# ScalarE issues the moves of y's last head pair, and the first products are reordered

## The diff under test

The opening is put in another order. w_out2 and the first two groups of w3 come in five pieces, one semaphore each, and the first two groups are multiplied in turns; 20 products stand ahead of the first visit, three of the last group are put behind the first `h_block`, and `W3_AT` changes. In units 0 and 1 the scores of levels 2 and 3 go to another pair of PSUM banks, so that levels 2 and 3 need not wait for the masking of levels 0 and 1. The loads are reordered, `split_x(1)` is put before the late part of the last early visit, and in the tiles ScalarE does a new visit ahead of the late part of the one before. The six moves per unit leave SyncE: ScalarE issues them on its own queue, right behind the copies of y and ahead of the next copies of q and k, once all three semaphore steps of those copies are in.

```diff
 EARLY = 2 * VISITS + 3
-W3_FIRST = 2 * F2
-W3_AT = [0, 4, 4, 2, 4, 5, 5, 5, 2, 3, 3, 3, 2]
+W3_PAIR = 2 * F2
+W3_FIRST = W3_PAIR + 4
+W3_LAST = 3
+W3_PIECES = [(0, 1), (1, 2), (2, 4), (4, 6), (6, 8)]
+W3_AT = [0, 3, 3, 2, 4, 4, 4, 4, 2, 3, 3, 4, 2]
 SPLIT_S = {5: 0, 7: 1, 9: 2, 11: 3}
...
     g_lo = [at(f"g_lo{n}", [P, TOK], F32R)[0] for n in range(RING)]
-    w3_sb = [at(f"w3_sb{r}", [P, F2, P], where=g_at + 4 * F2 * P * r)[0] for r in range(RING)]
+    w3_sb = [at(f"w3_sb{r}", [P, F2, P], where=g_at + 4 * F2 * P * (0, 3, 1)[r])[0] for r in range(RING)]
     x2_out, x2_out_at = at("x2_out", [P, DK, TOK])
...
+        def score_banks(u, l):
+            return more if u < 2 and l // 2 == 1 else sc
         def score_tile(l):
...
-            def move_last_pair(u):
-                sp.wait_ge(s_yc, 3 * u + 1)
-                for h in (1, 0):
-                    if h == 0:
-                        sp.wait_ge(s_yc, 3 * (u + 1))
-                    for k in range(DK):
-                        sp.dma_start(x_rows(u, slice(LANE * h + HD, LANE * (h + 1)), k),
-                                     y3[LANE * h + X3 * k:LANE * h + X3 * (k + 1), :]).then_inc(s_x3, 16)
             def store_x2(i):
...
-            w2_flat = w_out2_sb[:, :, :].rearrange("p a b -> p (a b)")
-            w3_flat = w3_sb[0][:, :, :].rearrange("p k m -> p (k m)")
-            def load_w_out2(n):
-                at = slice(2 * DM * n, 2 * DM * (n + 1))
-                sp.dma_start(w2_flat[:, at], w_out2[:, at]).then_inc(s_w2[n], 16)
-            sp.dma_start(w3_flat[:, 0:F2 * P // 2], w3t[0, :, 0:F2 * P // 2]).then_inc(s_w3_first, 16)
-            load_w_out2(0)
-            load_w_out2(1)
-            sp.dma_start(w3_flat[:, F2 * P // 2:], w3t[0, :, F2 * P // 2:]).then_inc(s_w3[0], 16)
-            load_w_out2(2)
-            load_w_out2(3)
-            load_w3(1)
+            for n, (k0, k1) in enumerate(W3_PIECES):
+                for m in range(2):
+                    sp.dma_start(w3_sb[m][:, k0:k1, :].rearrange("p k m -> p (k m)"), w3t[m, :, P * k0:P * k1])\
+                      .then_inc(s_first_w[n], 16)
+                sp.dma_start(w_out2_sb[:, k0:k1, :].rearrange("p a b -> p (a b)"), w_out2[:, DM * k0:DM * k1])\
+                  .then_inc(s_first_w[n], 16)
             sp.dma_start(kb_sb[0:ROWS, 0, :], kb[0, :, 0:WIDTH]).then_inc(s_k0, 16)
+            sp.dma_start(kb_sb[0:ROWS, 1, :], kb[0, :, WIDTH:2 * WIDTH]).then_inc(s_kb, 16)
             load_q(0)
-            sp.dma_start(kb_sb[0:ROWS, 1, :], kb[0, :, WIDTH:2 * WIDTH]).then_inc(s_kb, 16)
+            load_w3(2)
             sp.dma_start(masks_sb[:, :, :].rearrange("p a b -> p (a b)"), masks).then_inc(s_masks, 16)
             load_v_low(0)
-            load_w3(2)
             sp.dma_start(ident[:, :], identity).then_inc(s_const, 16)
...
             load_first(0)
+            load_w3(3)
             load_kb(1)
...
             load_q(1)
-            load_w3(3)
             sp.wait_ge(s_pv, 4)
...
             load_q(2)
-            move_last_pair(0)
             store_wp(1)
...
             sp.wait_ge(s_pv, LEVELS + 4)
+            load_w_in(2)
+            store_wp(3)
+            sp.wait_ge(s_tr, 4)
             load_v_low(2)
-            store_wp(3)
-            load_w_in(2)
             load_w3(7)
...
             load_w_out(1)
-            store_wp(5)
-            move_last_pair(1)
             load_kb(3)
             load_q(3)
+            store_wp(5)
             load_w_in(3)
             store_wp(6)
+            load_w_out(2)
             store_wp(7)
...
                     store_x2(i - 1)
-                else:
-                    load_w_out(2)
                 load_v_low(u + 1)
...
                     load_q(u + 2)
-                move_last_pair(u)
                 for b in range(2, NB):
...
                     load_kb(u + 3)
-                move_last_pair(u + 1)
                 if u + 2 < UNITS:
...
                 pe.wait_ge(s_kr, LEVELS * u + l)
-                if l % 2 == 0:
-                    pe.wait_ge(s_mask, LEVELS * u + l)
+                if l % 2 == 0 and (u >= 2 or l == 4):
+                    pe.wait_ge(s_mask, LEVELS * u + (2 if u < 2 else l))
+            banks = score_banks(u, l)
             for c2 in range(BLOCKS // 2):
...
                             kk = kw[l % 2][lane(h), HALF * j:HALF * (j + 1)]
-                        mm = pe.matmul(sc[HALF * par:HALF * (par + 1), h, at],
+                        mm = pe.matmul(banks[HALF * par:HALF * (par + 1), h, at],
                                        kk, halves(l, q_at(u, l)[lane(h), cols(j)], 1), start=True, stop=True)
...
             def w3_product(m, kk):
-                if m == 0:
-                    if kk == 0:
-                        pe.wait_ge(s_w3_first, 16)
-                    if kk == F2 // 2:
-                        pe.wait_ge(s_w3[0], 16)
-                    if kk % 2 == 0:
-                        pe.wait_ge(s_w2[kk // 2], 16)
+                if m < 2:
+                    if kk in [piece[0] for piece in W3_PIECES] and m == 0:
+                        n = [piece[0] for piece in W3_PIECES].index(kk)
+                        pe.wait_ge(s_first_w[n], 48)
                 elif kk == 0:
-                    pe.wait_ge(s_w3[m % RING], 16 * (m // RING + 1))
-                    if m >= 2:
-                        pe.wait_ge(s_wpc, m - 1)
+                    pe.wait_ge(s_w3[m % RING], 16 * ((m - 2) // RING + 1))
+                    pe.wait_ge(s_wpc, m - 1)
                 mm = pe.matmul(wp_bank[m % 2][:, 0:DM], w3_sb[m % RING][:, kk, :], w_out2_sb[:, kk, :],
...
-            for n in range(W3_FIRST):
+            for kk in range(F2):
+                w3_product(0, kk)
+                w3_product(1, kk)
+            for n in range(W3_PAIR, W3_FIRST):
                 w3_product(*divmod(n, F2))
...
                 done += W3_AT[s]
-            for n in range(done, F2 * F2):
+            for n in range(done, F2 * F2 - W3_LAST):
                 w3_product(*divmod(n, F2))
...
                     h_block(i, f)
+                    if i == 0 and f == 0:
+                        for kk in range(F2 - W3_LAST, F2):
+                            w3_product(F2 - 1, kk)
                     for u, k in visits_in(i, f):
...
             both = masks_sb[:, l, :].unsqueeze(1).unsqueeze(1).to_broadcast([P, 2, BLOCKS // 2, HALF])
-            src = sc[:, :, slot(l):slot(l) + SLOT].rearrange("p h (c s) -> p h c s", s=HALF)
+            src = score_banks(u, l)[:, :, slot(l):slot(l) + SLOT].rearrange("p h (c s) -> p h c s", s=HALF)
             dve.copy_predicated(score_tile(l), both, src).then_inc(s_mask, 1)
...
                 q_right(dve, u, 2 * k - 1)
+                if u < 2:
+                    q_right(dve, u, 2 * k)
                 masked_scores(dve, u, 2 * k - 2)
...
             if k == 1 or k == 2:
-                q_right(dve, u, 2 * k)
+                if u >= 2:
+                    q_right(dve, u, 2 * k)
                 masked_scores(dve, u, 2 * k - 1)
...
                 attention_dve(dve, s // VISITS, s % VISITS)
+                if s == EARLY - 1:
+                    split_x(1)
                 attention_dve_late(dve, s // VISITS, s % VISITS)
...
                     split_x(0)
-            split_x(1)
...
             ins.then_inc(s_yc, 1)
+            act.wait_ge(s_yc, 3 * (u + 1))
+            for h in (1, 0):
+                for k in range(DK):
+                    act.dma_start(x_rows(u, slice(LANE * h + HD, LANE * (h + 1)), k),
+                                  y3[LANE * h + X3 * k:LANE * h + X3 * (k + 1), :]).then_inc(s_x3, 16)
...
                 attention_act(act, s // VISITS, s % VISITS)
+                if s == EARLY - 1:
+                    split_x(1)
                 attention_act_late(act, s // VISITS, s % VISITS)
...
                     split_x(0)
-            split_x(1)
-            for m in range(copied, F2):
+            for m in range(copied, F2 - 1):
                 copy_wp(m)
...
                     g_high(F1 * i + f)
+                    if i == 0 and f == 0:
+                        copy_wp(F2 - 1)
+                    for u, k in visits_in(i, f):
+                        attention_act(act, u, k)
                     for u, k in visits_before(i, f):
                         attention_act_late(act, u, k)
-                    for u, k in visits_in(i, f):
-                        attention_act(act, u, k)
                     if i and f == LAG - 1:
```

More of the change, by code:

```diff
@@ L190, in build @@
         s_wclo = sem("wc_lo_written")
-        s_w2 = [sem(f"w_out2_loaded{r}") for r in range(F2 // 2)]
-        s_w3_first = sem("first_w3_half_loaded")
+        s_first_w = [sem(f"w_out2_and_first_w3_loaded{r}") for r in range(len(W3_PIECES))]
         s_w3 = [sem(f"w3_loaded{r}") for r in range(RING)]
```

## The computation

```python
# q, k, v, alpha: (4, 8, 768, 48)
for t in range(S):
    state = alpha[:, :, t, :, None] * state + np.einsum('bhd,bhe->bhde', k[:, :, t], v[:, :, t])
    y[:, :, t] = np.einsum('bhd,bhde->bhe', q[:, :, t], state)
x = y.transpose(0, 2, 1, 3).reshape(3072, 384)
h = x @ moe_w_in                                      # 384 x 2048
g = np.maximum(h, 0.0) + moe_alpha * np.minimum(h, 0.0)
x = g @ moe_w_out                                     # 2048 x 384
out = ((x @ w1) * (x @ w2)) @ w3 @ w_out              # w3: 1024 x 1024, w_out: 1024 x 384
```

## The kernel as it stood

| what | before |
|---|---|
| time, median of three runs | 874.59 us |
| the profiled execution's own time | 871.72 us |
| its span | 869.7 us |
| TensorE busy | 849.2 us (98%) |
| VectorE, ScalarE, GpSimd busy | 405.7, 288.3, 279.4 us |
| TensorE busy from 0 to 22, 22 to 44, 44 to 66, 66 to 88 and 88 to 110 us | 15.08, 18.54, 20.91, 18.10, 21.07 us |
| TensorE busy from 132 to 440 us | 308.00 of 308 us |

### One profiled run, no edit

One profiled execution on the slowest core, in us unless ns is written; L12 is line 12 of the kernel. 1 busy time (PEld: TensorE's weight loads), 2 busy tenths in 40 slices (PEclk: granted clock), 3 DMA queues, 4 the chain that ended last, 5 costly groups with the idle time before them and its releaser, 6 DMA issues.

```text
span 869.7 us, 21806 instructions
## 1 busy us (share of the span) xinstructions
PE 849.2 (98%) x9328; PEld 687.5 (79%) x9328; DVE 405.7 (47%) x584; ACT 288.3 (33%) x515; POOL 279.4 (32%) x272
## 2 busy tenths in 40 slices
PE   6898999999999999999999999999999999999998
PEld 4565788888888888888888888878888888888886
DVE  1565888655555555565655356423232222313221
ACT  2454444433334233423343234222222222222212
POOL 2653656555555555464544223300000000000000
PEclk9999999999999999999999999999999999999999
DMA  8785444332214221512220043020201001020000
GB/s 252 251 281 165 137 135 128 106 117 71 91 51 144 75 84 38 159 48 85 64 76 3 5 127 118 10 72 2 73 1 36 37 6 68 0 73 1 37 1 36
DMA packets 26943, 70.95 MB, mean 82 GB/s; under 512 B 4016, under 2 KB 7792, under 8 KB 25616
## 3 DMA queue, kind: packets, MB, share of 16 engines
q1 hardware_dynamic: 26848, 69.56, 25.5%
HBM read 57.36 MB, written 11.01 MB: 79 GB/s over the span
## 4 chain that ended last, share of the span: by engine, by line
PE 93%; DMA 2%; DVE 2%; ACT 1%; issue 1%; SPq 1%; POOL 1%; ACTq 0%; DVEq 0%; POOLq 0%
PE bank L291 15%; PE bank L292 15%; PE bank L293 15%; PE more_score_banks L291 8%; PE more_score_banks L292 7%; PE more_score_banks L293 7%; PE score_banks L596 4%; PE bank L615 4%; PE score_banks L292 4%; PE score_banks L293 4%; PE score_banks L291 4%; PE bank L708 3%; DMA k_and_decay<-k_and_decay_columns 1%; PE bank L660 1%; PE score_banks L640 1%; PE score_banks L627 1%
## 5 line engine op out<-in xcount | busy, mean ns | idle before, releaser
L1065 POOL TENSOR_TENSOR g_lo<-g,g_hi 128x512 fp32r<-128x512 f32 x96 | 128.2, 1336 | 205.3 <-ACT g_hi L1194 205.0
L1194 ACT CAST g_hi<-g 128x512 fp32r<-128x512 f32 x96 | 59.6, 621 | 297.9 <-DVE g L953 297.9
L951 DVE TENSOR_SCALAR g<-bank,alpha_sb 128x512 f32<-128x512 f32 x96 | 72.0, 750 | 181.6 <-PE bank L293 180.4
L994 DVE TENSOR_TENSOR ab<-a_sb,bank 128x512 f32<-128x512 f32 x48 | 33.0, 688 | 186.3 <-PE bank L293 126.3
L291 PE MATMUL bank<-x_hi,w_in_hi 128*128 128x512 f32 x288 | 112.9, 392 | 1.6 <-DVE g L953 1.6
L292 PE MATMUL bank<-x_lo,w_in_hi 128*128 128x512 f32 x288 | 112.2, 389 | 0.0
L293 PE MATMUL bank<-x_hi,w_in_lo 128*128 128x512 f32 x288 | 112.0, 389 | 0.0
L1013 POOL TENSOR_TENSOR k_decayed<-k_decayed,products 112x512 f32<-112x512 f32 x60 | 74.4, 1240 | 63.8 <-PE score_banks L596 59.7
L291 PE MATMUL more_score_banks<-g_hi,w_out_hi 128*128 128x512 f32 x192 | 80.2, 418 | 0.0
L292 PE MATMUL more_score_banks<-g_lo,w_out_hi 128*128 128x512 f32 x192 | 75.3, 392 | 0.0
L293 PE MATMUL more_score_banks<-g_hi,w_out_lo 128*128 128x512 f32 x192 | 75.0, 390 | 0.0
(11 more groups left out here) (101 smaller groups left out, 1578.3 us busy)
## 6 DMA issues: line engine op xcount, KB each, us to landing
k_and_decay<-k_and_decay_columns SPq DMA_DIRECT2D x11, 896.0 KB, 6.2
v_sets_sb<-v_sets SPq DMA_DIRECT2D x12, 768.0 KB, 4.7
q<-q_columns SPq DMA_DIRECT2D x12, 448.0 KB, 6.3
v_sets_sb<-v_sets SPq DMA_DIRECT2D x12, 384.0 KB, 4.1
v_rows_sb<-v_rows SPq DMA_DIRECT2D x12, 384.0 KB, 3.7
first_mlp_out<-x_out SPq DMA_DIRECT2D x18, 256.0 KB, 2.4
x_lo<-first_mlp_out SPq DMA_DIRECT2D x6, 768.0 KB, 4.8
out<-out_sb SPq DMA_DIRECT2D x18, 256.0 KB, 2.2
```

Source lines behind the costliest of these rows:

```text
L951: dve.tensor_scalar(t, h_bank[:, :], 0.0, alpha_sb[:, f:f + 1], ALU.min, ALU.mult).then_inc(s_neg, 1)
L994: dve.tensor_tensor(ab[f % 2][:, :], a_sb[f % 2][:, :], b_bank[f % 2], ALU.mult).then_inc(s_ab, 1)
L1065: pool.tensor_tensor(g_lo[n % RING][:, :], g[n % 2][:, :], g_hi[n % RING][:, :].bitcast(F32), ALU.subtract).then_inc(s_glo, 1)
L1194: act.copy(g_hi[n % RING][:, :], g[n % 2][:, :]).then_inc(s_ghi, 1)
```

## Forecast, written ahead of the run

TensorE, busy without a gap from 132 to 440 us, could win only opening idle time: about 8 us gained against some 6 lost to moves, about 2 net, 3.5 with freer SyncE and short waits; 871.0 us predicted, 865.5 to 877.0.

## Measured

Change in run time: +1.2%.

The changed kernel takes 884.67 us (median of four runs, 882.94 to 885.55) against 873.67 us before (872.26 to 877.33): a ratio of 1.0117, 95% interval 1.0098 to 1.0136. It is slower by 11 us where about 3.5 us less was forecast. The two profiled executions lie further apart, 885.55 against 871.72 us, so differences read from the traces sum to more than 11 us.

The account below looks back on a forecast made before the run.

Parts of the forecast that it names:

- Where the moves bite: Opening, units 1 and 2: ScalarE's six issues stand between copies of y and of q and k, delaying TensorE's score product.
- The moves' size: Opening: six issues hold ScalarE about 3.5 us; 2.5 to 3.5 us new TensorE idle in each unit, some 6 us.
- The one more product of w3: Opening, behind the visit: one added product hides 0.7 us of the new TensorE idle time from the moves.
- The gain of the opening: First 110 us, TensorE idle some 16 us: the change touches most of those waits and wins about 8 us together.
- Its items, as listed: Opening waits for first weights, masked scores, w3, g and k_decayed, shortened or filled; together made about 8 us.
- the first product's: Start of the opening: 5.6 us wait for weights; a smaller first piece brings the product about 1 us sooner.
- the masked scores': Opening: 2.7 us of waits in two places halve; unit 0's goes with the second bank pair, unit 2's stays.
- the one for k_decayed: Opening: 1.3 us wait, filled by four more products at the front and the earlier decay load.
- the wait for w3: Opening: 2.1 us wait shrinks because that load is issued earlier.
- ScalarE was said to have the time: In the tiles: the next visit comes two blocks later, and ScalarE, a third busy, has time for the moves.
- The way to the other side: Opening: ScalarE's six issues hold up both units by 5 us, tighter loads take half the gain; about 880 us.

## Review

### Why the prediction was wrong

The kernel became slower by 11 us, 884.67 against 873.67 us, for the most part because ScalarE issues the six moves ahead of its copies of q and k. TensorE's next score product needs those copies, in unit 2 by way of a masking on VectorE, so in units 1 and 2 of the opening it stood idle for 4.1 and 4.65 us, and ran behind each gap at the lower clock. With the moves given back to SyncE and the rest of the change kept, the kernel took 876.48 us, 8.2 us less; the rest is the new opening, which was to win 8 us and cost 3.5 against runs of the kernel before on the same chip. With the moves left on ScalarE's queue but placed behind the copies, it took 877.40 us. With the moves alone, in the old opening, it took 888.99 us.

- **Where the moves bite was right.** The prediction named the two visits of units 1 and 2 and the copies of q behind the issues. The trace shows it: issues at 48.10 and 77.82 us, the copies of q at 52.95 and 81.66, the score products at 53.68 and 83.97. It named the wrong one of unit 2's copies, though: the one at 72.11 us feeds the level behind; the score product at 73.41 hung on the one at 71.04, through VectorE's product at 71.93 and its masking from 72.54 to 73.27.
- **The moves' size was too small, and one term was missing.** Six issues were put at 3.5 us from a median of 0.589 us, and 2.5 to 3.5 us of new idle time at each place, 6 us in all. The issues took 4.73 and 3.72 us, and the new idle time was 4.1 and, as 1.34 us stood there already, 3.3 us. The one more product of w3 that was to hide 0.7 us stands behind unit 2's visit alone (four after three); behind unit 1's there is one fewer (four after five). The term that was missing is the clock. The scores, values and eight records of w3 (four products) behind the first gap took 7.53 us (53.68 to 61.21). Before, the same with ten records took 5.40 us (49.52 to 54.92); less two records of 0.34 us that is 4.7, so the lower clock cost 2.8 us. Behind the second gap the scores and values took 3.67 instead of 2.13 us and ten records of w3 4.26 instead of 3.42, another 2.4 us. Together 5.2 us. Up to a place where both kernels have done the same work the changed one is 11.5 us late; 5.4 us more of waits and these 5.2 us make 10.6 of them. The Trainium skill, in "TensorE: Matmul & The Clock Gate", section "Part 1: The HAM clock gate", says that the clock of an idle TensorE drops to half; the granted clock of 0.84 and 0.89 in the stretches with the gaps, 1.00 before, agrees. When the gaps were filled with other products the clock stayed at 1.00 behind both, but the median did not fall (886.24 us): the filling took more than it saved in waits, and the clock fell behind two other waits. Only the one execution of four whose granted clock was 1.000 was faster, 879.35 us. The 5.2 us are thus read from durations and not confirmed by a median.
- **The gain of the opening, put at 8 us, was the larger error.** Its items, as listed, add up to 7.4 us at most. With the opening alone the kernel was 0.38% slower (0.23 to 0.53%). The waits that the prediction listed did shrink: in that profile the first product's from 5.6 to 4.1 us, the masked scores' from 2.7 to 0.7, the one for k_decayed to nothing. But the wait for w3 did not (2.1 to 2.7 us), since four more products at the front need the third group of w3, whose load stands behind those of k and q. And TensorE's idle time came back in other places: spells with no releaser rose from 1.4 to 7.2 us in the first 100 us, the wait for state_in rose from 0.5 to 1.1 us, and one of 1.1 us for x_lo is new. Behind the last of these spells the clock fell: the first `h_block` took 3.6 us, the second 2.4. The step that failed is to add up waits as if nothing stood behind them. What stood behind them is above all TensorE's own instructions, a term that the prediction put at nothing: 7.2 us of waits for their blocks came where 8 us were to be won.
- **Those spells are waits for blocks of instructions; why the blocks come late stays open.** In all eight kernels that were run each spell without a releaser in the first 100 us, 27 of them beside the gaps at ScalarE's issues, ended at the first instruction of a block of 256 recorded TensorE instructions, 1.2 to 1.6 us after a packet of 16 KB on the instruction queue q8 had ended. The Trainium skill, in "Runtime: NRT & Kernel Launch", section "Instruction fetch mechanics", has instructions come in blocks of 256, fetched on a queue of their own, mostly hidden. The traces agree with the blocks and the queue; in the new opening the fetch was not hidden. There the packets of the five late blocks began 3.0 to 4.4 us after TensorE had begun the block ahead, against 0.8 to 2.0 us for the same blocks before. With fewer bytes loaded in units 1 to 3 both openings took the same time, 872.00 and 871.32 us: the opening's deficit goes with the loads, as far as these kernels tell, but its gain was not there even without them. The spells did not simply go with the bytes: of the new opening's five three went, one shrank to 0.5 and one grew to 2.8 us, while the old opening's sum rose from 1.4 to 5.0. They also hide behind other gaps: with the moves on ScalarE in the new opening they were 2.3 us, which is part of why the moves cost 8.2 us there and 16 in the old opening.
- **In the tiles the moves were not quite free.** ScalarE was said to have the time. TensorE was busy 308.00 of 308 us from 132 to 440 us with the moves on SyncE, and 306.41 with them on ScalarE ahead of the copies. Behind the copies it was 306.75, so here the place in the order is not the cause. From the first tile to the end the changed kernel lost another 2.3 us.

The way to the other side that the prediction named, ScalarE holding up both units, is the one that came, at 884.67 instead of 880 us: it put the opening's gain at half, and there was none.

### What to carry to other kernels

Issuing DMAs takes an in-order engine's time: six small ones took 3.7 to 5.4 us here without counting as busy. Put them behind whatever the critical engine waits for next; the same six issues on the same queue, three copies later, cost 7 us less. Price a gap on TensorE not by its length alone: behind two gaps of over 4 us here, the work that followed took over 2 us longer each time. And look, before waits are added up as gains, at what else would hold the engine in their place; here that was above all the arrival of its own instructions.

### What the runs showed of the hardware that was not expected

An issue takes about as long on ScalarE's queue as on SyncE's: medians of 0.611 and 0.589 us. TensorE idles at times in the middle of a loop with no wait in it, until 1.2 to 1.6 us after the packet with its next 256 instructions has ended. In the old opening, at the same two places of TensorE's program, it did so for 1.55 and 2.13 us with the moves on ScalarE, for 1.55 and 2.41 us with fewer bytes loaded, and not at all in the kernel before. A spell of 2.8 us in the new opening with fewer bytes was followed by a lower clock (0.92 from 44 to 66 us). The length of one wait does not tell whether the clock falls: behind 2.56 us of waiting for w3 in the changed kernel eight records took 2.85 us, behind 2.15 us at the same place in the kernel with filled gaps 4.24 us.
